# Expert tile of a mixture-of-experts kernel: next rows turned with the first half of the activations, output products ordered high parts first

### Which function is being tuned?

```python
def _moe_ref(x, w_gate, w_local, w1, w2):
    ...
            h = np.maximum(x[b, s] @ w1[e], 0.0)
            out[b, s] = p[e] * (h @ w2[e])
    ...
def reference(**kwargs):
    ...
    attn_out = _attn_ref(**attn_kwargs)
    ...
    x = _moe_ref(x=x, **moe_kwargs)
    return _moe2_ref(x=x, **moe2_kwargs)
```

### What does the change do?

The next tile's rows are turned right behind the first half of the activations, instead of ahead of the output products. The output products are no longer taken in threes. Those of the first half with the high activations come first (three blocks of two, then the second turn, then one block of two), then the four with the low ones; the second half follows in the same order. There are waits of their own for the high and for the low parts. The number of products and transposes stays the same.

```diff
--- before.py
+++ after.py
@@ -1662,10 +1662,17 @@
                         last = nc.tensor.transpose(bank_b[:, half, n * P:(n + 1) * P], hid[:, (4 * half + n) * P:(4 * half + n + 1) * P], ident[:, :])
                     last.then_inc(h_turned[half], 1)
 
-                def output(s, fs):
+                def rows_of(part_, s, f):
+                    return part_[s][:, DK * F + f * D:DK * F + (f + 1) * D]
+
+                def by_high(s, fs):
                     for f in fs:
-                        last = three(bank_c[:, 0, :], [h[:, f * P:(f + 1) * P] for h in (hid_hi, hid_lo)],
-                                     [w[s][:, DK * F + f * D:DK * F + (f + 1) * D] for w in (w_hi, w_lo)], f == 0, f == FK - 1)
+                        for part_ in (w_hi, w_lo):
+                            mm(bank_c[:, 0, :], hid_hi[:, f * P:(f + 1) * P], rows_of(part_, s, f), start=f == 0 and part_ is w_hi, stop=False)
+
+                def by_low(s, fs):
+                    for f in fs:
+                        last = mm(bank_c[:, 0, :], hid_lo[:, f * P:(f + 1) * P], rows_of(w_hi, s, f), start=False, stop=f == FK - 1)
                     return last
 
                 def tile(s):
@@ -1678,16 +1685,20 @@
                     hidden(s, 0, [2, 3]).then_inc(h_done[0], 1)
                     hidden(s, 1, [0, 1])
                     turn_hidden(0)
+                    turn_tile(t + 1)
                     hidden(s, 1, [2, 3]).then_inc(h_done[1], 1)
-                    turn_tile(t + 1)
                     pe.wait_ge(w_split[PIECES - 1], e + 1)
                     pe.wait_ge(y_out_set, t * 2 + 2)
+                    pe.wait_ge(h_hi_set[0], t + 1)
+                    by_high(s, [0, 1, 2])
+                    turn_hidden(1)
+                    by_high(s, [3])
                     pe.wait_ge(h_lo_set[0], t + 1)
-                    output(s, [0])
-                    turn_hidden(1)
-                    output(s, [1, 2, 3])
+                    by_low(s, [0, 1, 2, 3])
+                    pe.wait_ge(h_hi_set[1], t + 1)
+                    by_high(s, [4, 5, 6, 7])
                     pe.wait_ge(h_lo_set[1], t + 1)
-                    output(s, [4, 5, 6, 7]).then_inc(y_done, 1)
+                    by_low(s, [4, 5, 6, 7]).then_inc(y_done, 1)
 
                 with pe.If(slot == 0):
                     tile(0)
```

### Where does the old version spend its time?

One profiled execution on the slowest core, in us unless ns is written; L12 is line 12 of the kernel. 1 busy time (PEld: TensorE's weight loads), 2 busy tenths in 40 slices (PEclk: granted clock), 3 DMA queues, 4 the chain that ended last, 5 costly groups with the idle time before them and its releaser, 6 DMA issues.

```text
span 519.5 us, 9188 instructions
## 1 busy us (share of the span) xinstructions
PE 499.7 (96%) x2873; PEld 425.6 (82%) x2874; DVE 330.7 (64%) x686; ACT 258.6 (50%) x577; POOL 148.9 (29%) x200
## 2 busy tenths in 40 slices
PE   6899999899699999999999999999999999999997
PEld 6687888786478888888888888889889889989985
DVE  2678777865875273829383974658388368459691
ACT  3766675643073282837474855567433362452410
POOL 7057001602043122222121332305153153234300
PEclk8999999999699999999999999999999999999999
DMA  9998555773048156657474894211003002000101
GB/s 154 262 246 193 118 118 177 249 256 124 25 131 295 40 174 230 201 203 243 181 266 142 300 390 156 85 60 61 1 1 122 0 2 94 27 0 0 62 0 61
DMA packets 71862, 70.76 MB, mean 136 GB/s; under 512 B 51008, under 2 KB 51024, under 8 KB 71824
## 3 DMA queue, kind: packets, MB, share of 16 engines
q1 hardware_dynamic: 65232, 54.60, 35.3%
q0 software_dynamic: 3824, 12.35, 6.7%
q10 hardware_dynamic: 2768, 3.35, 2.0%
HBM read 58.74 MB, written 11.54 MB: 135 GB/s over the span
## 4 chain that ended last, share of the span: by engine, by line
PE 89%; DVE 5%; SPq 2%; issue 2%; DMA 1%; ACT 0%; DVEq 0%; ACTq 0%
PE bank_a L1626 10%; PE bank_a L1628 10%; PE bank_a L1627 10%; PE bank_c L1626 8%; PE bank_c L1628 8%; PE bank_c L1627 8%; PE bank_b L1628 4%; PE bank_b L1627 4%; PE bank_b L1626 4%; PE bank_b L1458 4%; PE bank_c L1472 3%; PE bank_b L1662 3%; PE bank_c L1471 3%; PE bank_a L1448 2%; PE bank_t L1411 2%
## 5 line engine op out<-in xcount | busy, mean ns | idle before, releaser
L1265 DVE TENSOR_TENSOR w_lo<-mix_w,w_hi 128x1024 fp32r<-128x1024 f32 x64 | 74.6, 1219 | 0.0
L875 ACT ACTIVATE w_hi<-mix_w 128x1024 fp32r<-128x1024 f32 x64 | 64.3, 1062 | 12.0 <-issue 12.0
L1626 PE MATMUL bank_c<-w_hi,hid_hi 128*128 128x512 f32 x128 | 52.7, 412 | 0.0
L794 ACT ACTIVATE region<-region,neg_max 128x256 f32<-128x256 f32 (+1 forms) x96 | 46.0, 482 | 13.2 <-DVE neg_max L1049 13.1
L1626 PE MATMUL bank_a<-w_hi,xe_hi 128*128 128x512 f32 x128 | 51.4, 402 | 0.6 <-DVE xe_lo L1271 0.6
L1628 PE MATMUL bank_a<-w_hi,xe_lo 128*128 128x512 f32 x128 | 50.1, 391 | 0.0
L1628 PE MATMUL bank_c<-w_hi,hid_lo 128*128 128x512 f32 x128 | 50.0, 391 | 0.0
L1627 PE MATMUL bank_a<-w_lo,xe_hi 128*128 128x512 f32 x128 | 49.9, 390 | 0.0
L1627 PE MATMUL bank_c<-w_lo,hid_hi 128*128 128x512 f32 x128 | 49.8, 389 | 0.0
L726 POOL DMA_INDIRECT y_tokens<-region,row_out x17 | 25.1, 1479 | 71.5 <-ACT region L915 70.5
L1286 DVE TENSOR_TENSOR hid_lo<-bank_b,hid_hi 128x512 fp32r<-128x512 f32 x32 | 22.1, 692 | 35.8 <-ACT hid_hi L908 18.1
(11 more groups left out here) (312 smaller groups left out, 1215.2 us busy)
## 6 DMA issues: line engine op xcount, KB each, us to landing
mix_w<-in_moe_w SPq DMA_DIRECT2D x64, 512.0 KB, 5.7
region<-in_q SPq DMA_DIRECT2D x16, 192.0 KB, 4.2
region<-in_v SPq DMA_DIRECT2D x16, 192.0 KB, 2.9
x_rows<-x_tok POOLq DMA_DIRECT2D x4, 768.0 KB, 5.8
out<-region SPq DMA_DIRECT2D x12, 256.0 KB, 2.0
region<-in_k SPq DMA_DIRECT2D x15, 192.0 KB, 4.5
region<-y_tokens ACTq DMA_DIRECT2D x9, 256.0 KB, 2.9
mix_w<-in_moe_w_k SPq DMA_DIRECT2D x4, 512.0 KB, 6.4
```

What stands on the lines that cost most here:

```text
L794: nc.scalar.activation(src, src, ACT.Exp, bias=neg_max[:, c:c + 1], scale=-1.0, accum_out=row_sum[:, c:c + 1]).then_inc(probs_ready, 1)
L875: nc.scalar.activation(w_hi[s][:, piece(n)], raw[:, piece(n)], ACT.Copy).then_inc(w_hi_split, 1)
L1265: tt(w_lo[s][:, piece(n)], raw[:, piece(n)], w_hi[s][:, piece(n)], ALU.subtract).then_inc(w_split[n], 1)
L1626: mm(out, lhs[0], rhs[0], start=first, stop=False)
```

### How fast was the old version?

| What | Value |
|---|---|
| Time, median of 3 runs | 521.65 us (520.21 to 529.1) |
| The profiled execution: time, span | 521.23 us, 519.5 us |
| TensorE busy (PE) | 499.7 us, 96% |
| VectorE busy (DVE) | 330.7 us, 64% |
| ScalarE busy (ACT) | 258.6 us, 50% |
| Chain that ended last | PE 89%, DVE 5% |
| w1 products of a tile (bank_a), three groups of 128 | 51.4, 49.9 and 50.1 us |
| w2 products of a tile (bank_c), three groups of 128 | 52.7, 49.8 and 50.0 us |
| Weight pieces, low parts (L1265), x64 | 74.6 us, 1219 ns each |
| Transposes of activations (L1662) | x128, eight in a tile |

### Faster or slower?

The kernel now needs 0.79% more time.

The changed kernel is slower: 524.92 us (median of 26 runs, 522.9 to 533.58) against 520.4 us (median of 26 runs of the kernel before). The ratio is 1.0079, 95% interval 1.0055 to 1.0103, so about 520.4 x 0.0079 = 4.1 us.

The account below looks back on a forecast made before the run. TensorE was taken to bound the expert loop. New waits of 2.2 us, perhaps 0.5 more, less at most 0.8 of old ones, gave about +1.8 on 521.65, 523.4; predicted 523.2 us, 8 chances in 10 between 520.8 and 525.2.

Parts of the forecast that it names:

- TensorE issues without a pause: Expert loop: TensorE runs back to back, 0.227 us a product, 0.114 us a transpose; keeping all 60 instructions frees no issue time.
- VectorE's chain behind the second turn: Weight-splitting tiles: chain starts 0.68 us later with 0.41 us spare, so TensorE waits about 0.27 us; eight tiles, 2.2 us.
- old waits: TensorE's only waits in the expert loop, 0.6 us once and 0.2 us for the first activation; at most 0.8 us removable.
- the sum: Expert loop: 2.2 us of new waits, perhaps 0.5 more, less at most 0.8 of existing ones: about +1.8 us.
- The way to the other side: Expert loop: loosened needs remove 0.8 us and VectorE's chain has spare time, as the copy may start at once; 520.8 us.

### Why the direction was right and the size too small

The change makes the expert loop 4.1 us longer; the forecast was about 1.8 us. The main cause is the place of the second turn of the activations. It stands 0.65 us later in the tile (3.61 us after the first turn instead of 2.96), because six output products instead of three come ahead of it. Through it VectorE sets the low part of the second half 0.66 us later, and two chains that had less slack than that start from there. With this turn and that of the next rows in their old places and all the rest of the change kept, the kernel took 519.68 us, ratio 0.9987 to the kernel before (0.9949 to 1.0025), and its loop 196.20 us against 196.15. With the change whole the loop took 200.25 us, and the kernel 524.92 against 520.4. No run moves the second turn later with nothing else changed; that its lateness does it, by these two chains, is read from the traces.

**Right: TensorE issues without a pause, so there was nothing to gain.** The forecast took 0.227 us a product and 0.114 us a transpose, and no price for switching between them. That fits where nothing waits. The four transposes of the next rows, put next to the four of the activations, saved nothing. Where no wait falls in either stretch, a tile of the changed kernel takes 3.61 + 8.65 = 12.26 us, of the kernel before 12.27.

**Right: VectorE's chain behind the second turn binds in the tiles that split weights.** Copy, low part, next rows' low parts, five weight pieces and the next activation follow each other without a pause. The forecast was that the chain starts 0.68 us later with 0.41 us to spare, so a wait of 0.27 us each. Measured, the low part starts 0.66 us later against the first turn, the next activation ends as much later, and the turn waits 0.30 us. The 0.41 us held 0.06 us for the hand-over, which can't be spared; and the eight splitting tiles gave seven such waits, six of 0.30 us and one of 0.60 us where two splitting tiles follow each other (forecast: 0.5 us more for that, measured 0.3). The eighth splitting tile came behind the long one, where TensorE was late already. Their sum is 2.4 us, against 2.7 forecast (before old waits were taken off).

**Mis-sized: what a wait costs beside itself.** After each of these waits the stretch from the held-up first turn to the second takes 3.69 us instead of 3.61. What causes it is not shown. Seven times 0.08 are 0.6 us that the sum did not have. With only the next rows' turn moved ahead another wait showed the same: a second turn held up by 0.14 us cost its tile 0.21.

**Missed: TensorE's own way round the loop.** In the changed kernel the first weight load of a tile is late by more than 0.15 us at 11 of the 15 passages from one tile to the next, and no other engine is what it waits for. The forecast had no term for this. Before the next tile's first product TensorE's own sequencer has to load the tile's slot and expert into registers (0.30 us each), take two to four branches (0.07 to 0.30 us each) and set up its semaphore tests; the trace has records of these. From the end of the second half's low part on VectorE, the last wait of a tile, to the next tile's first weight load there were always 3.04 us in the kernel before. In the changed kernel that time is 2.37 to 2.88 us. It is 2.36 to 2.87 us with one weight piece moved ahead of the low part on VectorE, which set the low part later still; there the gaps grew from 3.5 to 6.8 us of idle loader. So it is a floor. In both kernels the first record of this control work starts 0.06 us after the low part's end, and the last one ahead of the load stands 0.09 us before each load that is late. The kernel before had 0.16 us more than the largest of these times (0.05 more than the 2.99 us seen once with the last wait moved up); the later second turn took that away. Where no wait for VectorE covers it, it makes the stretch to the next first turn longer by 0.30, 0.25, 0.05, 0.41 and 0.06 us, together 1.1 us. The three parts make 2.4 + 0.6 + 1.1 = 4.1 us, the 4.10 us of the loop. The 2.4 to 2.9 us run from when the wait is met, and not from where it stands: an extra wait, long met, three products from the end of each tile left the loop at 196.15 us, and the real one moved four products up left it at 200.48.

The Trainium skill, page "Perfetto Trace Analysis", section "Sequencer Loop", says that engine instructions are pushed into a queue, where they wait for their semaphores, while control instructions are executed by the sequencer itself. This case's trace agrees in so far as the loop's control work is hidden behind queued products in the kernel before and shows up as "issue" after. It differs in that a wait that is not yet met, carried by a product's weight load, holds the control work back too: the first control record starts only when the low part is set (0.06 us behind it), at each of the 15 ends of tiles. The Trainium skill, page "Advanced Engine Details and Errata", section "Control Flow Timing", gives about 108 ns for a compare-and-branch. The records of this loop show 0.07 to 0.33 us for one; at one end of a tile of the changed kernel they and the two register loads make 1.25 of 2.77 us, and the rest is register operations and pauses between the records, which nothing here explains one by one.

**Wrong: taking off 0.8 us of old waits.** The forecast subtracted them as the most that could be won. The 0.6 us ahead of the first tile stayed at 0.6. The 0.2 us was idle time of the weight loader at one first turn, where two splitting tiles follow each other, and the array itself did not stop. In the changed kernel the loader idles 0.9 us at that same turn, and the array 0.5: it is the long wait of 0.60 us counted above. So the change could win neither, and neither belonged in the sum. Without the subtraction the sum would have been 2.7 instead of 1.8.

**The base.** The three runs given had a median of 521.65 us, 26 runs one of 520.4. That the forecast of 523.2 lies so near the measured 524.92 is in part luck: the high base hides 1.25 us of a difference that was forecast as about 1.6 to 1.8 us and measured as 4.1.

**The way to the other side fell.** It held that VectorE would have time to spare, as the copy may start at once instead of behind a weight piece. The copy did start at once (ScalarE idle for 0.25 us ahead of it, where it had been busy), and VectorE did have an idle 0.66 us, but ahead of the low part, where it is of no use to the chain behind it. Moving a weight piece into it removed all but one of the waits at the turns and made the low part 0.39 us later. The loop's way round then took more than had come back: the loop was 201.36 us long.

**Why more than three products stand there.** With the next rows' transposes moved ahead, only output products are left to fill the time of ScalarE's activation of the second half. With the transposes moved alone, three products were too few and the kernel took 523.56 us; with the whole change but two products it took 527.49. Four transposes (0.46 us) moved off a place where they filled a wait had to be replaced with something, and each replacement that was run (two, three and six products) was dearer than leaving them there. Four products were not run. An estimate from the figures above: the turn would stand 0.23 us later than in the kernel before, which is less than the 0.36 us that VectorE's chain can spare (0.41 less the hand-over), and leave about 2.8 us for the way round the loop, so nearly nothing would be lost.

### What carries over to other kernels?

Where an engine issues without a pause, as TensorE does here, reordering its work has next to nothing to gain and can lose. Before moving a hand-over later, follow each chain behind it round to its next use, across the end of the tile, and compare the shift with its slack. One of those chains is the engine's own loop control: note the time from the last wait met in a tile to the next tile's first instruction, and keep it. Work that looks free to move may be the filler of somebody's latency.

### What was not expected of the hardware?

- TensorE's way round this loop takes 2.4 to 2.9 us from the moment its last wait is met, different from tile to tile but nearly alike from run to run in the same tile. With 3.04 us there are no gaps, and only the sequencer's own records show it.
- A wait that a weight load carries holds the sequencer back until it is met, although the array is still busy with earlier products: the first record of the loop's control work starts 0.06 us after VectorE's low part is set, 1.5 us before the loader comes to that weight load (269.79 and 271.25 us in one tile).
- A register load from SBUF on TensorE's sequencer takes 0.30 us, and a compare-and-branch 0.07 to 0.33 us.
- Waits that are met cost nothing measurable (loop 196.15 us with one more in each tile, and without).
- Two limits can hide each other. With VectorE's wait removed the loop was not faster than with it (201.36 against 200.25 us), since the edit that removed it moved the other limit.
- A wait of TensorE at a transpose cost 0.07 to 0.08 us beyond its own length.
